# Chunks of the linear attention in two halves, for batches 1 to 3 of a fused attention, gate and MLP kernel

### Which function is being tuned?

```python
# attention: B, H, S, DH = 4, 8, 768, 48
for t in range(S):
    state = alpha[:, :, t, :, None] * state + np.einsum('bhd,bhe->bhde', k[:, :, t], v[:, :, t])
    y[:, :, t] = np.einsum('bhd,bhde->bhe', q[:, :, t], state)
# gated projection, d_model 384: causal convolution of 5 taps, sigmoid
x = (1 / (1 + np.exp(-gate_pre)) * (x @ w_val)) @ w_out
# mixing and MLP
u = x + np.real(np.fft.fft(np.fft.fft(x, axis=1), axis=2))
un = (u - mu) / np.sqrt(var + 1e-06)
out = u + np.maximum(un @ w_ch1, 0.0) @ w_ch2        # 384 -> 1536 -> 384
```

### What was edited?

For batches 1 to 3 a chunk is handled as two halves of 64 tokens. Scores are formed only within each half, as 64x64 blocks at [half of the key tokens, half of the query tokens]; what the second half needs of the first goes through a state in the middle of the chunk. The values and the state lie in one tile (keyed), the masked scores and the scaled queries in another (asked), so that y of a half is one contraction over 112 or 128 rows (64 in the first half of a batch's first chunk). The key-value sum comes in two parts of 64 tokens, and the last chunk of a batch now needs the first of them. ScalarE moves the scaled queries between partition halves, copies the second half's scores out of PSUM (GpSimd then masks them in place), and copies middle and carried state into keyed; VectorE masks the first half's scores and adds the two states. Keys are scaled apart from the queries and turned one visit earlier. The DRAM trip writes in four transfers with 32-element runs and reads in one. A visit is now y of chunk c, then sum and scores of chunk c+1. For batches 2 and 3 the first sum and the second chunk's decay work lie in the front.

```diff
-        sch += attention(n, 1, "load", "inv", "scale")
-    sch += [("zsum", b, 0, 0), ("oddrow", b, 0, 0)]
+        sch += attention(n, 1, "load", "inv", "kmul")
+    sch.append(("zsum", b, 0, 0))
+    if 0 < b < B - 1:
+        sch += attention(n, 0, "sum")
+    sch.append(("oddrow", b, 0, 0))
+    if 0 < b < B - 1:
+        sch += attention(n, 0, "state", "mid") + attention(n, 1, "blk")
...
     if b == 0:
-        sch += attention(n, 0, "scale")
...
+        sch += attention(n, 0, "kmul", "qmul")
+    sch += [("t", b, 0, 0), ("t", b, 1, 0), ("comb", b, 0, 0), ("zsum", b, 2, 0)]
+    if 0 < b < B - 1:
+        sch += attention(n, 1, "qmul", "kx")
+    return sch
...
-
-FIRST = {"pair": (0, 13), "stat": (5, 19), "scores": (1, 7, 10, 14, 18, 22), "y": (7, 10, 14, 18, 22, 25),
-         "load": (None, 3, 7, 10, 14, 18, 26), "inv": (None, 4, 8, 11, 15, 19, 28), "scale": (None, 5, 9, 12, 16, 20, 30),
...
+FIRST = {"pair": (0, 13), "stat": (5, 19), "scores": 1, "sum": 5, "y": (8, 11, 15, 18, 22, 26),
+         "load": (None, 1, 4, 10, 13, 17, 26), "inv": (None, 2, 5, 10, 13, 17, 28), "kmul": (None, 3, 6, 11, 14, 18, 30),
+         "kx": (0, 4, 7, 11, 14, 18, 31), "qmul": (None, 3, 9, 12, 16, 19, 30), "ux": ((6, 8), (17, 19)),
...
-LATER = {"pair": (0, 6), "stat": (2, 9), "scores": (None, 1, 6, 10, 14, 18), "y": (2, 6, 10, 14, 18, 21),
-         "load": (None, None, 3, 6, 10, 14, 22), "inv": (None, None, 4, 7, 11, 15, 24), "scale": (None, None, 5, 8, 12, 16, 26),
-         "kx": (None, 1, 5, 9, 13, None, 27), "ux": ((5, 7), (13, 15)),
...
+LATER = {"pair": (0, 6), "stat": (2, 9), "scores": None, "sum": None, "y": (3, 7, 11, 15, 19, 22),
+         "load": (None, None, 1, 5, 9, 13, 22), "inv": (None, None, 2, 6, 10, 14, 24), "kmul": (None, None, 3, 7, 11, 15, 26),
+         "kx": (None, None, 3, 7, 11, 15, 27), "qmul": (None, None, 4, 8, 12, 16, 26), "ux": ((5, 7), (13, 15)),
...
-        for c in range(-1, NCH):
-            s = plan["y"][c] if c >= 0 else plan["scores"][0]
-            if s is not None:
-                slots[s] += attention(n, c, "sum", "y", "state") if c >= 0 else []
-                slots[s] += attention(n, c + 1, "scores", "kt", "mask") if c + 1 < NCH else []
+        for kind in ("kmul", "kx", "qmul"):
+            for c, s in enumerate(plan[kind]):
+                if s is not None and (c < NCH or n + 1 < B):
+                    slots[s] += attention(*((n, c) if c < NCH else (n + 1, 0)), kind)
+        if plan["scores"] is not None:
+            slots[plan["scores"]] += attention(n, 0, "scores", "kt", "mask")
+            slots[plan["sum"]] += attention(n, 0, "sum", "state", "mid") + attention(n, 1, "blk", "kt")
+        else:
+            slots[0] += attention(n, 1, "kt")
+        for c, s in enumerate(plan["y"]):
+            slots[s] += attention(n, c, "y")
+            if c + 1 < NCH:
+                slots[s] += attention(n, c + 1, "sum", "scores", "state", "mid", "mask")
+            if c + 2 < NCH:
+                slots[s] += attention(n, c + 2, "blk", "kt")
...
-        dram = nc.dram_tensor("turned_blocks", (len(KEYS_AT), 128, NP * CH), F32, kind="Internal").ap()
+        dram = nc.dram_tensor("turned_blocks", (len(KEYS_AT), 32, 16 * NP, 32), F32, kind="Internal").ap()
...
+        by_head = evens_odds.rearrange("j e p t -> j e (p t)")[:, :, 0:NP * HC].rearrange("j e (p t) -> j e p t", p=NP)
+        key_sums = evens_odds.rearrange("j e p t -> j e (p t)")[:, :, NP * HC:NP * (HC + DH)].rearrange(
+            "d a (p v) -> d a p v", p=NP)
...
+            if b >= HALVES_FROM and c % 2:
+                return (q_in, k_in, a_in), (lam, kd3, None)
...
+        def place_of(half, e):
+
+            return e if half == 0 else 1 - e
...
                     x = KEYS_AT[w]
                     sp.wait_ge(s_kx, x + 1)
-                    sp.dma_start(dram[x], turned[:, :]).then_inc(s_kaway, 16)
-                elif kind == "kt" and b >= KEYS_FROM:
+                    for i in range(4):
+                        sp.dma_start(dram[x].rearrange("j (q a) i -> a j q i", a=4)[i],
+                                     turned[32 * i:32 * i + 32, :].rearrange("j (q i) -> j q i", i=32)).then_inc(s_kaway, 16)
+                elif kind == "kt" and b >= HALVES_FROM:
                     x = KEYS_AT["kx", b, a, 0]
-                    sp.wait_ge(s_kaway, 16 * (x + 1))
-                    sp.wait_ge(s_sum, updates(n) - 1)
-                    for i in range(4):
-                        sp.dma_start(kdT[32 * i:32 * i + 32, :, :, :].rearrange("j a p i -> j a (p i)"),
-                                     quarters(dram[x], i)).then_inc(s_kback, 16)
+                    sp.wait_ge(s_kaway, 64 * (x + 1))
+                    sp.wait_ge(s_sum, summed(n - 1))
+                    sp.dma_start(kdT[:, :, :, :].rearrange("t p a i -> t (p a i)"),
+                                 dram[x].rearrange("j (b q) i -> b j (q i)", b=4)).then_inc(s_kback, 16)
...
+                    pool.memset(asked[32:64, :, 1, :, 0, :], 0.0).then_inc(s_clear, 1)
+                elif kind == "mask" and b >= HALVES_FROM:
+                    n = b * NCH + a
+                    formed = asked[HC:CH, n % 2, 1, :, :, :].rearrange("j p f t -> j (p f) t")
+                    pool.wait_ge(s_clear, 2)
+                    wait_for(pool, s_maskb, late(n))
+                    pool.wait_ge(s_late, late(n) + 1)
+                    pool.affine_select(out=formed, in_=formed, compare_op=ALU.is_ge, fill=0.0, base=0,
...
+                elif kind == "qmul":
+                    n = b * NCH + a
+                    act.wait_ge(s_clear, 2)
+                    act.wait_ge(s_qd, n + 1)
+                    moved = asked[:, n % 2]
+                    act.activation(moved[64:64 + DH, 0, :, 0, :], moved[0:DH, 0, :, 1, :], ACT.Copy).then_inc(s_dup, 1)
+                    act.activation(moved[0:DH, 1, :, 0, :], moved[64:64 + DH, 1, :, 1, :], ACT.Copy).then_inc(s_dup, 1)
+                elif kind == "mask" and b >= HALVES_FROM:
+                    n = b * NCH + a
+                    act.wait_ge(s_sc, n + 1)
+                    act.wait_ge(s_dup, 2 * late(n) + 2)
+                    if a > 0:
+                        act.wait_ge(s_mid, late(n) + 1)
+                        act.wait_ge(s_stn, added(n))
+                    act.activation(asked[HC:CH, n % 2, 1, :, :, :], by_head[HC:CH, ::-1].rearrange("j e p t -> j p e t"),
+                                   ACT.Copy).then_inc(s_late, 1)
+                elif kind == "mid":
+                    n = b * NCH + a
+                    act.wait_ge(s_mid, late(n) + 1)
+                    act.wait_ge(s_y, n - 1)
+                    for e in range(2):
+                        last = act.activation(keyed[0:DH, a % 2, 1, :, 64 * e:64 * e + DH], middle[64 * e:64 * e + DH, :, :],
+                                              ACT.Copy)
+                    last.then_inc(s_midc, 1)
+                elif kind == "blk":
+                    n = b * NCH + a
+                    act.wait_ge(s_st, updates(n - 1))
+                    act.wait_ge(s_y, n - 1)
+                    for e in range(2):
+                        last = act.activation(keyed[64:64 + DH, a % 2, 0, :, 64 * e:64 * e + DH],
+                                              carried[64 * e:64 * e + DH, :, :], ACT.Copy)
...
+                elif kind == "kmul":
+                    dve.wait_ge(s_kin[c % 2], keys_loaded(b, c))
+                    dve.wait_ge(s_inv, n + 1)
+                    dve.tensor_tensor(tokens(kd_), k_t[:, :, :], tokens(kd_), ALU.mult).then_inc(s_kd, 1)
+                elif kind == "qmul":
+                    dve.wait_ge(s_in[c % 2], queries_loaded(b, c))
+                    dve.wait_ge(s_y, n - 1)
+                    dve.tensor_tensor(asked[:, n % 2, :, :, 1, :], by_halves(q_t[:, :, :]), by_halves(tokens(lam_)),
...
+                        dve.wait_ge(s_dup, 2 * late(n) + 1)
+                        dve.tensor_tensor(asked[0:HC, n % 2, 0, :, :, :], by_head[0:HC].rearrange("j e p t -> j p e t"),
+                                          mask[0:HC, 0:HC].unsqueeze(1).unsqueeze(1).broadcast_to([HC, NP, 2, HC]),
+                                          ALU.mult).then_inc(s_mask, 1)
...
+                    dve.wait_ge(s_sum, summed(n))
+                    dve.wait_ge(s_sc, n + 1)
+                    wait_for(dve, s_midc, late(n))
+                    dve.wait_ge(s_st, updates(n - 1))
+                    before = carried if c > 0 else starts[:, :, 1:1 + DH]
+                    dve.tensor_tensor(middle, key_sums[:, 0], before, ALU.add).then_inc(s_mid, 1)
+                    if c < NCH - 1:
+                        dve.wait_ge(s_mid, late(n) + 1)
+                        dve.wait_ge(s_blk, updates(n - 1))
+                        dve.tensor_tensor(carried, key_sums[:, 1], middle, ALU.add).then_inc(s_stn, 1)
+                        dve.wait_ge(s_stn, added(n))
+                        dve.wait_ge(s_fin, n + 1)
```

(112 more changed lines are left out.)

84 lines of the change are left out of this document (59 added, 25 removed).

### What did one profiled run look like?

One profiled execution on the slowest core, in us unless ns is written; L12 is line 12 of the kernel. 1 busy time (PEld: TensorE's weight loads), 2 busy tenths in 40 slices (PEclk: granted clock), 3 DMA queues, 4 the chain that ended last, 5 costly groups with the idle time before them and its releaser, 6 DMA issues.

```text
span 546.9 us, 13458 instructions
## 1 busy us (share of the span) xinstructions
PE 539.7 (99%) x5539; PEld 519.1 (95%) x5539; DVE 397.7 (73%) x874; ACT 207.3 (38%) x487; POOL 13.0 (2%) x29
## 2 busy tenths in 40 slices
PE   8999999999999999999999999999999999999997
PEld 7989999899999999999999999999999999999997
DVE  8998889989857786989767486998936484653322
ACT  5555554424352135325262134325334133422221
POOL 0010000000000000000000000000000000000000
DMA  8878111444212010455322001246300000022000
GB/s 267 245 271 302 44 44 55 125 153 129 71 53 75 31 44 24 135 138 172 96 62 68 29 1 45 85 139 189 90 1 30 28 2 1 1 59 78 13 28 30
DMA packets 36301, 47.21 MB, mean 86 GB/s; under 512 B 11632, under 2 KB 25200, under 8 KB 35984
## 3 DMA queue, kind: packets, MB, share of 16 engines
q1 hardware_dynamic: 34080, 40.97, 25.3%
q0 software_dynamic: 1728, 5.11, 2.7%
q10 hardware_dynamic: 432, 0.27, 0.2%
HBM read 35.32 MB, written 11.01 MB: 85 GB/s over the span
## 4 chain that ended last, share of the span: by engine, by line
PE 92%; DVE 5%; issue 1%; ACT 1%; DVEq 0%; POOL 0%; POOLq 0%
PE bank L1083 44%; PE bank L1172 27%; PE evens L1110 4%; PE bank L1157 4%; PE bank L1152 3%; PE bank L1240 2%; PE bank L1203 2%; PE sums L1134 2%; DVE w_lo L1006 1%; PE bank L1179 1%; PE bank L1274 1%; PE bank L1209 1%; PE bank L1284 1%; PE sums L1119 1%; DVE h_lo L1065 0%
## 5 line engine op out<-in xcount | busy, mean ns | idle before, releaser
L1065 DVE SCALAR_TENSOR_TENSOR h_lo<-bank,h_hi 128x256 fp32r<-128x256 f32 x144 | 60.1, 418 | 93.9 <-ACT h_hi L802 89.5
L1083 PE MATMUL bank<-unT_hi,w_hi 128*128 128x256 f32 x432 | 123.3, 285 | 0.9 <-DVE h_lo L1065 0.7
L1083 PE MATMUL bank<-unT_lo,w_hi 128*128 128x256 f32 x432 | 122.2, 283 | 0.0
L802 ACT ACTIVATE h_hi<-bank 128x256 fp32r<-128x256 f32 x144 | 55.0, 382 | 175.3 <-PE bank L1083 175.1
L1083 PE MATMUL bank<-unT_hi,w_lo 128*128 128x256 f32 x432 | 121.4, 281 | 0.0
L1172 PE MATMUL bank<-w_hi,h_hi 128*128 128x384 f32 x288 | 98.8, 343 | 0.0
L1172 PE MATMUL bank<-w_lo,h_hi 128*128 128x384 f32 x288 | 97.6, 339 | 0.0
L1172 PE MATMUL bank<-w_hi,h_lo 128*128 128x384 f32 x288 | 97.3, 338 | 0.0
L1083 PEld LDWEIGHTS bank<-unT_hi,w_hi 128*128 128x128 f32 x432 | 81.2, 188 | 3.3 <-DVE h_lo L1065 1.2
L1083 PEld LDWEIGHTS bank<-unT_hi,w_lo 128*128 128x128 f32 x432 | 81.6, 189 | 0.0
L1083 PEld LDWEIGHTS bank<-unT_lo,w_hi 128*128 128x128 f32 x432 | 81.4, 189 | 0.0
(11 more groups left out here) (187 smaller groups left out, 958.5 us busy)
## 6 DMA issues: line engine op xcount, KB each, us to landing
v_in<-in_v_dram SPq DMA_DIRECT2D x24, 224.0 KB, 3.0
w_raw<-in_w_dram SPq DMA_DIRECT2D x2, 2304.0 KB, 10.6
a_in<-in_alpha_dram SPq DMA_DIRECT2D x44, 96.9 KB, 2.3
q_in<-in_q_dram SPq DMA_DIRECT2D x44, 96.0 KB, 2.2
k_in<-in_k_dram SPq DMA_DIRECT2D x44, 96.0 KB, 2.3
turned_blocks<-turned SPq DMA_DIRECT2D x15, 256.0 KB, 2.3
kdT<-turned_blocks SPq DMA_DIRECT2D x60, 64.0 KB, 2.0
out_dram<-u POOLq DMA_DIRECT2D x18, 192.0 KB, 2.3
```

Source lines behind the costliest of these rows:

```text
L802: act.activation(h_hi[:, f % HBUF, :], ps[:, 0:GW], ACT.Relu).then_inc(s_hi, 1)
L1065: dve.scalar_tensor_tensor(h_lo[:, f % HBUF, :], ps[:, 0:GW], 0.0, h_hi[:, f % HBUF, :].bitcast(F32), ALU.max, ALU.subtract).then_inc(s_re ...
L1083: last = pe.matmul(ps, l, r, start=(i == 0), stop=(i == len(mms) - 1))
```

### How fast was the old version?

| | |
|---|---|
| median time of 3 runs | 548.45 us (548.25 to 548.53) |
| span of the profiled execution | 546.9 us |
| TensorE matmul busy | 539.7 us, 99%, 5539 instructions |
| VectorE busy | 397.7 us, 73%, 874 instructions |
| ScalarE busy | 207.3 us, 38%, 487 instructions |
| GpSimd busy | 13.0 us, 2%, 29 instructions |
| granted TensorE clock | 1.00 in every stretch |

### Did it help?

New time over old: 1.121, so slower.

The changed kernel takes 615.34 us (median of 4, 614.06 to 616.37) against 548.42 us: 1.121 times as long, 95% interval 1.120 to 1.123. It was forecast at 532.5 us.

A forecast was written before the change was run, and what follows sets the result against it. TensorE was taken as the bound (busy 99%, 92% of the chain). Savings of 17.3 and 1.8 us less 0.6 gave 18.5; less 2.5 of stalls, 16 us off: 532.5 us, range 528 to 541.

The forecast's parts named there:

- 18.5 us less TensorE work: TensorE, batches 1 to 3: 17.3 us off 15 visits, 1.8 off three first chunks, 0.6 more in three last chunks.
- 2.5 us of new stalls: All engines: 2.5 us allowed in all, against the TensorE work saved, for ScalarE's added work and its wait on VectorE.
- ScalarE's copies and their wait for VectorE: ScalarE, before evictions feeding TensorE: query moves, score and state copies, waiting for the middle state; within 2.5 us of stalls.
- GpSimd's part: GpSimd's mask of the scores: it has three h steps of time; no separate cost given.
- 1.15 us a visit: TensorE's visit for one chunk: from 3.10 us to 1.71, taken as 1.95 with changes of tile shape.
- not 14: TensorE's y and scores: 64-column pieces on four tiles at 14 ns each; y 0.90 us, scores 0.45 us.
- The strongest way to be slower: TensorE visits: pieces keep 27 ns, 0.4 us more, late evictions 0.5 more: 13.5 us over 15, 562 us; slower 0.06.

### Why was the prediction wrong?

The forecast was 16 us faster, from 18.5 us less TensorE work and 2.5 us of new stalls. Measured is 67 us slower.

**The main cause is that the turned keys come back from DRAM later than the sum wants them.** The change makes the trip longer: 9.4 us at the least from the end of VectorE's transpose to the sum, where one of 6.1 us before had made no sum wait. It also leaves the trip less time. The sum of a chunk mostly stands four h steps after its transpose, where it was mostly five, and the visits are shorter. In the nine of 18 trips in front of whose sum TensorE stands idle, the keys needed 9.4 to 13.9 us, and TensorE was ready for them after 6.1 to 9.8 us. It waits 0.7 to 5.5 us each time, 32.6 us together. The clock falls in the same stretches: it is 0.84 from 275 to 330 us, which hold two such waits of 4.1 and 5.5 us, and 1.00 there when the trip is not made. With everything else as it is, making the trip only once, so that all later sums use the first chunk's keys, takes the kernel from 615.3 to 590.2 us; with ScalarE's waits gone too it is worth 48 us (608.5 to 560.2). How the loss divides between the longer trip and the shorter distance was tested only for the read.

**Which part of the trip.** Reading the same bytes in four transfers of 32 rows and not in one of 128 rows, whose source has 4 as its slowest dimension, shortens the read by about 2 us and takes the kernel from 615.3 to 596.3 us. That is 19 of the 25 us that the whole trip gives when it alone goes. The four writes still cost 2.6 us of issuing where one took 0.34, and the read is issued 4.2 us after the first write where it was 2.2. The writes alone were not put back, so their share is told only by the timeline. In four of the nine late trips 1.0 to 3.5 us more pass before the writes are issued; such delays of up to 4.2 us stand in the kernel before too. The Trainium skill (DMA: Bandwidth & Descriptors, "Why a DMA increments its semaphore by 16 and not by 1") has a copy run on the largest number of engines up to 16 that divides the slowest dimension of both sides, which is 4 for the one read (4 and 128) and 16 for each of the four (32 and 32). The traces agree: while the one read is alone in the queues, the share of the 16 engines is 0.26, about four engines' worth, and from its issue to the sum it is 5.1 us at the least, against 3.3 us with four reads, the four issues included.

**The second cause is ScalarE waiting for VectorE in front of the evictions that feed TensorE.** ScalarE works in order. Its copy of the middle state waited up to 6.0 us for VectorE, 55 us in 17 waits, and the copies of the queries another 22.5. Without the trip, taking these waits away and keeping every copy brought the kernel from 590.2 to 560.2 us, and TensorE's waits for evictions (h_lo) from 22.1 to 6.3 us; cutting the copies to one element as well brought only 6 us more. So most of it is not the 37 us of work added to ScalarE but what ScalarE waits for. Half of it hangs on the order of steps: with the state ahead of the scaling and turning of the next keys and queries, and the trip gone, the kernel took 574.5 and not 590.2 us. That edit moved the steps of all engines; that VectorE's scaling and turning ahead of the state are what counts is argued from the timeline. A move of the copies to the next h step, where they pile up behind another wait, gained nothing (591.8 us).

**The two hide each other.** Taking away only ScalarE's waits brings 7 us, because TensorE then reaches the sums earlier and the keys are not back: its wait for them grows from 32.5 to 37.8 us. Together the two are worth 55 us of the 67 lost (615.3 to 560.2 us), where one at a time they gave 25 and 7.

**The step that failed** is the allowance of 2.5 us for new stalls. The forecast named ScalarE's copies and their wait for VectorE, which was right in kind, and gave them a share of 2.5 us, where their waits alone measured 7 us with the trip and 30 us without it. The trip through DRAM was not in the sum at all: the diff changes both of its transfers and the distance between the transpose and the sum, and neither was set against the time of a visit. Only GpSimd's part was compared with h steps. The sum had no term for the clock either, which had been 1.00 throughout; at a mean of 0.953 I estimate that it cost up to 29 us.

**The work saved was nearly right.** Forecast were 1.15 us a visit and 18.5 us in all. A visit went from 3.10 to 2.16 us, 0.94 less: y took 16 ns and the scores 19 ns an instruction and not 14, and the sum got dearer, 0.36 to 0.50 us, on 64x64 tiles. The strongest way to be slower, narrow pieces at 27 ns each, did not happen. The run with neither trip nor waits and hardly any copies has a span of 552.5 us, TensorE busy for 531.7 and a mean clock of 0.991, so by the same estimate up to 5 us lost to the clock. 552.5 - 20.8 - 5.0 = 526.7 us of work are left, against 539.7 before: about 13 us saved.

**What is left.** That run took 553.8 us, 21 more than forecast. About 5 us are the work not saved, 5 the clock, and 11 idle time over what was allowed. Of the 13.6 us by which TensorE is idle longer than in the kernel before, 8 lie between 58 and 110 us, where the first MLP begins. That stretch in the kernel before, then in that run (stretch, PE busy, PEld, VectorE, ScalarE, GpSimd, clock, DMA share, GB/s):

```profile
58.00:110.00 52.00, 51.10 (x530) 48.29 (x530) 47.56 (x98) 26.76 (x53) 0.00 (x0) 1.00 0.22 63
58.00:110.00 52.00, 43.10 (x427) 40.28 (x426) 43.45 (x91) 24.38 (x55) 0.66 (x1) 0.94 0.16 42
```

There TensorE waits 6.0 us in two waits for the low parts of the weights (w_lo), which VectorE makes between its other work, and 2.7 us in front of the one sum whose trip is still made. In the kernel before it does not wait for w_lo. Which of VectorE's new steps delays them was not tried.

### What carries over to other kernels?

When a change moves a producer and its consumer in the order of work, put the whole way between them (issue, landing, read back, the engine's queue ahead of it) beside the time that the new order leaves, transfer by transfer: here at least 9.4 us stood against 6.1 to 9.8, and half of the chunks lost up to 5.5 us. An in-order engine that feeds the bottleneck should not wait for a third engine in front of its evictions; without the trip 30 us hung on such waits and 6 us on the work itself. And where one wait can hide another, take them away alone and together: one alone gave 7 us or 25, both gave 55.

### What did the runs show of the hardware?

A DMA of 256 KB in 128 rows of 2 KB, whose source has 4 as its slowest dimension, needed at least 5.1 us from issue to use; the same bytes in four transfers of 32 rows at least 3.3 us, the four issues included. A write of 64 KB in runs of 128 bytes takes the issuing queue 0.63 us (median), one of 256 KB in rows of 2 KB 0.35 us. Pieces of 48 columns on 64x64 tiles of the array cost 15.6 ns each (the sums, 32 in 0.50 us) and pieces of 64 columns on 48x64 tiles 19 ns (the scores); pieces of 64 columns on 112x32 and 128x32 tiles cost 16 ns (y), where on 128x32 tiles 48 columns had cost 11 ns and 128 columns 27 to 31 ns. TensorE's mean granted clock fell from 1.00 to 0.953 in a kernel where it stands idle 10% of the span and not 1%.
